# Powers of the decay for q: eight doubling steps on VectorE, or two one-row products and one multiplication

## The chip, the cores and the metric

One core of a Trainium2 chip runs the whole program. The metric is the device time of one execution in microseconds (us). TensorE (PE) has a granted clock: 1.00 in the profile's columns is 2.4 GHz, 0.50 is 1.2 GHz. The other engines in the tables are VectorE (DVE), ScalarE (ACT), GpSimd (POOL) and SyncE (SP), which here only issues loads.

## The reference

Three layers in a row, all in fp32, for batch 2 and 768 tokens of 512 features:

```
# 1. linear attention, 8 heads of 64, one decay lam per head, in blocks with a carried state
intra = (q k^T * lam^(i-j) for i >= j) v
inter = (q * lam^(i+1)) state
state = lam^block * state + (k * lam^(block-1-j))^T v
out   = intra + inter
# 2. routed experts: 8 experts, 512 -> 1024 -> 512, one expert per token
#    (argmax of the logits, or the previous token's expert), scaled by the softmax
# 3. channel mix: xk, xr = mixes of y with the token before;
#    out = sigmoid(xr w_r) * (relu(xk w_k)^2 w_v)
```

The kernel's blocks of the attention are 128 tokens, so that there are 6 per batch and 12 in all ("tiles" t = 0 to 11). What the change touches is the factor `lam^(i+1)` by which q is scaled before its product with the carried state.

## The kernel before, in words

Each engine runs a program written out by hand; order between engines is by semaphores that one engine raises and another waits for. Within an engine, the order of the text is the order of the work.

The attention stage goes over the 12 tiles. Per tile, PE does `scores` (k^T q for 8 heads, L941), `update` (the state's new part, L955), `within_chunk` (L973), `from_state` (scaled q by the old state, L985), and, for the tile before, `x_logits` (L993) and `x_transposes` (L1000). `scores` runs one tile ahead. The tiles 0 and 6 begin a batch and have no state, so that for them `from_state` is left out.

DVE prepares the decay table once (`decay`, a scan, L648: `decay[j, a, h, i]` is lam^(i-j) for i >= j, with the two heads of a pair under a = 0 and 1), multiplies the scores by it (`decayed_scores`, writes AT, L665, two instructions per tile), keeps the state (`old_state`, `new_state`, L676 to L688), scales q (`scale_q`, writes qsT, L671) and copies logits (L693). The powers that `scale_q` needs lie in `qscale` [128 partitions, 4 pairs, 128 positions]; partitions 0 to 63 hold one head of each pair and 64 to 127 the other. `q_powers` builds them in tile 0's turn by one copy and seven multiplications that double the length, each waiting for the one before. `scale_q(1)` stands behind it, and `from_state(1)` on PE waits for `scale_q(1)`.

POOL scales k for the state's update (`decayed_k`, writes kdec, L383) and, from tile 3 on, makes the low halves of the first expert's weights (L390); ACT makes their high halves (L456), copies PE's results out (L461, L466) and issues the stores of x. SP issues all loads into rings of four tiles: the load of q and k of tile t waits for the scores and the scaled q of tile t - 4 (L293 to L302).

Behind the attention stand the routing (a chain of short steps on DVE, PE and POOL), the experts (PE) and the channel mix (PE). PE's bank `psX`, into which the change writes, is first used by `x_transposes(0)`.

Of the kernel before, what the change touches and what calls it, by code (L numbers as in the profile page):

```python
# [25 lines left out]
ALU = mybir.AluOpType  # L26
# [8 lines left out]
P = 128  # L35


def mixer_kernel(nc, qk, kv, lam2, w_gl, w1, w2, mu, w_k, w_v, w_r, out):
    B, S, D = out.shape
    DH = 64  # L40
# [4 lines left out]
    NT = B * NC  # L45
    N = B * S
    KD, KF = D // P, F // P
    HP = H // 2
# [15 lines left out]
    with ctx:  # L64
        def sb(name, shape, dt=F32):
            return ctx.enter_context(nc.sbuf_tensor(name, shape, dt))
# [4 lines left out]
        def sem(name):  # L71
            return ctx.enter_context(nc.semaphore(name))
# [24 lines left out]
        def lay(at, end, *wanted):  # L97

            got = []
            for w in wanted:  # L100
                tensor, at = placed((at + 31) // 32 * 32, *w)
                got.append(tensor)
            assert at <= end, (at, end)
            return got
# [15 lines left out]
        dstate, decay = a_bufs[-2:]  # L120
# [7 lines left out]
        qscale, zrows = lay(TEMP, TEMP + 7168, ("qscale", [P, HP, P]), ("zrows", [P, D]))  # L128
# [25 lines left out]
        lam_sb = sb("lam_sb", [P, 3 * HP])  # L154
# [37 lines left out]
        psQ, psK, psS0, psS1, psO, psU, psX, psL = bank  # L192
# [5 lines left out]


        names = ("lam_in decay_done ident_rows_done ident_done zeros_done wg_in"  # L200
                 " mu_in omu_done qs_done scores_ps AT_done kdec_done update_ps"
                 " dstate_done state_done o_ps keep_done xT_done x_ps x_stored logits_ps logits_done"
                 " iotas_done dve_step code_done code_ps run_done run_ps onehot_done upto_done place_ps exp_in exp_done"
                 " row_done value_done slot_row_done col_hit_done slot_col_done slots_ps slots_done x_slots_done y_slots_done num_done"
# [4 lines left out]
        s = {n: sem("s_" + n) for n in names.split()}  # L209
# [9 lines left out]
        def flat(ap):  # L219
            return ap.rearrange("p a b -> p (a b)")  # L220

        def by(ap, n):

            return ap.rearrange("p (a b) -> p a b", a=n)
# [34 lines left out]
        def has_state(t):  # L259
            return t % NC > 0  # L260

        def hands_on(t):
            return t % NC < NC - 1
# [359 lines left out]
        def _(dve):  # L623
            steps = [0]

            def link(ins):

                steps[0] += 1
                ins.then_inc(s["dve_step"], 1)
                dve.wait_ge(s["dve_step"], steps[0])  # L630
# [19 lines left out]

            def q_powers():

                link(dve.tensor_copy(qscale[:, :, 0:1], lam_sb[:, 0:HP].unsqueeze(2)))
                n = 1
                while n < P:
                    link(dve.tensor_tensor(qscale[:, :, n:2 * n], qscale[:, :, 0:n],
                                           qscale[:, :, n - 1:n].to_broadcast([P, HP, n]), ALU.mult))
                    n *= 2

            def decayed_scores(t):  # L660
                for a in range(2):
                    dve.wait_ge(s["scores_ps"], t * 2 + a + 1)
                    if t >= 2:
                        dve.wait_ge(s["o_ps"], t - 1)
                    dve.tensor_tensor(AT[t % 2][:, a, :, :], by(psS[a][:, :], HP), decay[:, a, :, :], ALU.mult).then_inc(s["AT_done"], 1)  # L665

            def scale_q(t):
                if t >= 2:
                    dve.wait_ge(s["o_ps"], t - 1)
                dve.wait_ge(qk_in[t % RING], 16 * (t // RING) + 16)  # L670
                dve.tensor_tensor(qsT[t % 2], qk_sb[t % RING][:, 0, :, :], qscale, ALU.mult).then_inc(s["qs_done"], 1)  # L671

            def old_state(t):
                u = nth_update(t)
                dve.wait_ge(s["state_done"], u)
                dve.tensor_tensor(dstate, state[(u - 1) % 2], qscale[:, :, P - 1:P].to_broadcast([P, HP, DH]), ALU.mult).then_inc(s["dstate_done"], 1)  # L676
                dve.wait_ge(s["dstate_done"], nth_update(t) - t // NC)

            def new_state(t):
                u = nth_update(t)  # L680
                dve.wait_ge(s["update_ps"], u + 1)
                if t >= 1:
                    dve.wait_ge(s["o_ps"], t)
                added = by(psU[:, 0:HP * DH], HP)
                if has_state(t):
                    ins = dve.tensor_tensor(state[u % 2], added, dstate, ALU.add)
                else:
                    ins = dve.tensor_copy(state[u % 2], added)  # L688
                ins.then_inc(s["state_done"], 1)

            def logits_copy(t):
                dve.wait_ge(s["logits_ps"], t + 1)
                dve.tensor_copy(logits[:, t, :], psL[:, 0:E + 1]).then_inc(s["logits_done"], 1)  # L693

            dve.wait_ge(s["decay_done"], 2)
            decayed_scores(0)
            for t in range(NT):
                if t + 1 < NT:
                    decayed_scores(t + 1)
                if hands_on(t):  # L700
                    if has_state(t):
                        old_state(t)
                    new_state(t)
                if t == 0:
                    q_powers()
                if t + 1 < NT and has_state(t + 1):
                    scale_q(t + 1)
                if t > 0:
                    logits_copy(t - 1)
# [212 lines left out]
        def _(pe):  # L922
# [10 lines left out]
            def scores(t):  # L933
                pe.wait_ge(qk_in[t % RING], 16 * (t // RING) + 16)
                if t >= 1:
                    pe.wait_ge(s["AT_done"], 2 * t)
                qT, kT = (qk_sb[t % RING][:, i, :, :] for i in range(2))
                for pair in range(HP):
                    for a in range(2):
                        r = slice(DH * a, DH * (a + 1))  # L940
                        mm = pe.matmul(psS[a][:, pair * P:(pair + 1) * P], lhsT=kT[r, pair, :], rhs=qT[r, pair, :],  # L941
                                       start=True, stop=True)
                        if pair == HP - 1:
                            mm.then_inc(s["scores_ps"], 1)
# [51 lines left out]
            def x_transposes(t):  # L996
                if t >= 1:
                    pe.wait_ge(s["keep_done"], FIRST + t)
                for a in range(KD):
                    mm = pe.transpose(psX[:, a * P:(a + 1) * P], xT[t % 2][:, a, :], ident[:, :])  # L1000
                mm.then_inc(s["x_ps"], 1)

            scores(0)
            pe.wait_ge(s["wg_in"], 16)
            for t in range(NT):
                if t + 1 < NT:
                    scores(t + 1)
                if hands_on(t):
                    update(t)
                within_chunk(t)  # L1010
                if has_state(t):
                    from_state(t)
                if t > 0:
                    x_logits(t - 1)
                    x_transposes(t - 1)
            x_logits(NT - 1)
            x_transposes(NT - 1)

            pe.wait_ge(s["keep_done"], FIRST + NT)
# [6 lines left out]
                      start=True, stop=True).then_inc(s["run_ps"], 1)  # L1026
# [7 lines left out]
            for n in range(NT):  # L1034
# [3 lines left out]
                mm = pe.matmul(psS0[:, 0:COLS], lhsT=slot_row[:, n, :], rhs=slot_col[:, n, :], start=(n == 0), stop=(n == NT - 1))  # L1038
# [79 lines left out]
            def k_product(f, c):  # L1118

                return three_products(bank[f % 4][:, 0:HB], [w[:, c, f * P:(f + 1) * P] for w in wk_parts],  # L1120
                                      [x[:, c, :] for x in (xkh, xkl)], start=(c == 0), stop=(c == KD - 1))
# [32 lines left out]
            for c in range(KD):  # L1154
                pe.wait_ge(s["mixl_done"], c + 1)
                for f in range(4):
                    mm = k_product(f, c)
# [65 lines left out]
```

## Time and profile before

| | us |
|---|---|
| median of 3 runs | 464.5 |
| lowest, highest | 461.63, 465.8 |
| profiled execution, its own time | 460.99 |
| its span in the profile | 459.2 |
| attention stage in it, to the last copy of x (L466) | 0 to about 63 |
| routing | about 63 to 85 |
| experts | about 85 to 274 |
| channel mix | about 277 to the end |

The profiled execution lies 3.5 us below the median of the runs, and the runs themselves lie 4.2 us apart. The page's first part gives PE 94% of the span, DVE 56%, ACT 42% and POOL 20%; its 40 slices of 11.5 us show DMA moving 406 to 409 GB/s in the second to the fifth.

### The profile page before, as it was taken

How to read it: one execution, taken by the hardware profiler on the slowest of the kernel's cores; microseconds unless marked ns; L12 is line 12 of the kernel's file. 1: busy time of each engine (PE TensorE's matmuls, PEld its weight loads, DVE VectorE, ACT ScalarE, POOL GpSimd, SP SyncE). 2: the span in 40 equal slices, each digit the busy share in tenths (PEclk: the TensorE clock that was granted, in tenths of full speed). 3: DMA queues.
4: the chain of work that ended last, by engine and by line, in shares of the span. 5: the costliest groups of instructions: out<-in, count | busy, mean ns of one | idle time of the engine just before them, and what ended most of it. 6: DMA issues, size and time to landing. Idle time of an engine off the chain costs nothing.

```text
span 459.2 us, 8437 instructions
## 1 busy us (share of the span) xinstructions
PE 433.8 (94%) x3031; PEld 389.8 (85%) x3032; DVE 259.2 (56%) x413; ACT 194.3 (42%) x318; POOL 93.7 (20%) x103
## 2 busy tenths in 40 slices
PE   6999986799999999999999975999999999999997
PEld 6788876799999999989898954998898899889985
DVE  5787947636566565657574745964445254534401
ACT  1345420618181818181817143865337154633400
POOL 6167804203232222222232320000000000000000
PEclk9999976999999999999999995999999999999999
DMA  8999950452929292919194408000000010000001
GB/s 300 406 409 409 407 206 22 147 202 87 369 84 374 70 381 67 399 51 394 53 365 177 149 24 290 7 1 23 25 24 0 30 38 0 23 23 23 1 23 46
DMA packets 27417, 70.37 MB, mean 153 GB/s; under 512 B 3136, under 2 KB 3136, under 8 KB 27392
## 3 DMA queue, kind: packets, MB, share of 16 engines
q1 hardware_dynamic: 22416, 57.68, 33.7%
q0 software_dynamic: 2816, 9.18, 5.4%
q10 hardware_dynamic: 2160, 3.18, 1.9%
q8 instruction: 16, 0.26, 0.2%
q14 instruction: 9, 0.07, 0.1%
HBM read 59.27 MB, written 10.75 MB: 152 GB/s over the span
## 4 chain that ended last, share of the span: by engine, by line
PE 88%; POOL 3%; DVE 3%; DMA 2%; issue 2%; ACT 1%; SPq 0%; POOLq 0%; DVEq 0%
PE bank L1045 25%; PE bank L1047 25%; PE bank L1046 25%; PE bank L993 2%; PE bank L941 2%; PE bank L929 2%; PE bank L1056 2%; POOL wl L390 2%; PE bank L973 1%; PE bank L1115 1%; PE bank L985 1%; PE bank L1000 1%; DMA keep<-y_dram 1%; PE bank L955 1%; POOL slot_col L409 1%
## 5 line engine op out<-in xcount | busy, mean ns | idle before, releaser
L1045 PE MATMUL bank<-xh,wh 128*128 128x256 f32 x256 | 72.5, 283 | 2.4 <-issue 2.4
L804 DVE TENSOR_TENSOR wl<-raw,wh 128x1024 fp32r<-128x1024 f32 x64 | 73.4, 1218 | 1.5 <-ACT wh L499 1.5
L1046 PE MATMUL bank<-xl,wh 128*128 128x256 f32 x256 | 72.5, 283 | 0.0
L1047 PE MATMUL bank<-xh,wl 128*128 128x256 f32 x256 | 72.5, 283 | 0.0
L499 ACT ACTIVATE wh<-raw 128x1024 fp32r<-128x1024 f32 x64 | 61.7, 1054 | 1.5 <-issue 1.1
L1045 PEld LDWEIGHTS bank<-xh,wh 128*128 128x128 f32 x256 | 49.1, 192 | 3.0 <-issue 2.7
L1045 PE MATMUL bank<-wh,hh 128*128 128x512 f32 x128 | 50.6, 396 | 0.0
L1046 PE MATMUL bank<-wl,hh 128*128 128x512 f32 x128 | 50.0, 390 | 0.0
L1047 PE MATMUL bank<-wh,hl 128*128 128x512 f32 x128 | 49.9, 390 | 0.0
L1046 PEld LDWEIGHTS bank<-xl,wh 128*128 128x128 f32 x256 | 49.1, 192 | 0.3
L1047 PEld LDWEIGHTS bank<-xh,wl 128*128 128x128 f32 x256 | 49.1, 192 | 0.0
L799 DVE COPY y_sb<-bank 128x512 f32<-128x512 f32 x16 | 11.1, 692 | 65.9 <-PE bank L1047 65.9
L1045 PE MATMUL bank<-xkh,wh 128*128 128x384 f32 x128 | 43.4, 339 | 0.0
L1047 PE MATMUL bank<-xkh,wl 128*128 128x384 f32 x128 | 43.0, 336 | 0.0
L1046 PE MATMUL bank<-xkl,wh 128*128 128x384 f32 x128 | 43.0, 336 | 0.0
L440 POOL DMA_INDIRECT y_dram<-y_sb,y_slots x16 | 16.9, 1058 | 127.4 <-DVE y_sb L799 127.4
L495 ACT ACTIVATE hh<-bank 128x512 fp32r<-128x512 f32 x32 | 19.1, 596 | 53.4 <-PE bank L1047 52.7
L1045 PE MATMUL bank<-wh,kkh 128*128 128x512 f32 x96 | 37.4, 390 | 0.0
L1046 PE MATMUL bank<-wl,kkh 128*128 128x512 f32 x96 | 37.4, 389 | 0.0
L1047 PE MATMUL bank<-wh,kkl 128*128 128x512 f32 x96 | 37.4, 389 | 0.0
L874 DVE TENSOR_TENSOR kk<-kk 128x384 f32<-128x384 f32 x32 | 17.7, 557 | 32.0 <-ACT kk L575 32.0
L490 ACT ACTIVATE xh<-bank 128x512 fp32r<-128x512 f32 x18 | 9.9, 595 | 60.6 <-PE bank L1056 60.6
(162 smaller groups left out, 820.7 us busy)
## 6 DMA issues: line engine op xcount, KB each, us to landing
raw<-in_w_dram SPq DMA_DIRECT2D x64, 512.0 KB, 6.6
qk_sb<-in_qk_dram SPq DMA_DIRECT2D x12, 512.0 KB, 10.0
kv_sb<-in_kv_dram SPq DMA_DIRECT2D x12, 512.0 KB, 9.8
x_dram<-keep ACTq DMA_DIRECT2D x12, 256.0 KB, 6.3
keep<-y_dram SPq DMA_DIRECT2D x12, 256.0 KB, 5.0
out_dram<-o_sb SPq DMA_DIRECT2D x12, 256.0 KB, 2.0
raw<-in_w_k_dram SPq DMA_DIRECT2D x4, 512.0 KB, 10.3
raw<-in_w_v_dram SPq DMA_DIRECT2D x4, 512.0 KB, 7.8
```

Source lines behind the costliest of these rows:

```text
L390: pool.tensor_tensor(out=parts[0][1][:, c, :], in0=raw[:, c, :], in1=parts[0][0][:, c, :].bitcast(F32), op=ALU.subtract).then_inc(s["first ...
L440: pool.indirect_dma_start(out=y_dram[:, :], out_offset=bass.IndirectOffsetOnAxis(ap=y_slots[:, a:a + 1], axis=0), in_=y_sb[a], in_offset=N ...
L490: act.activation(xh[:, :, a * P:(a + 1) * P], by(psT[a][:, :], KD), ACT.Copy).then_inc(s["xh_done"], 1)
L495: act.activation(hh[:, 2 * f:2 * f + 2, :], by(psH[f][:, :], 2), ACT.Relu).then_inc(s["hh_done"], 1)
L499: act.activation(parts[1 - p][0][:, c, :], raw[:, c, :], ACT.Copy).then_inc(s["part_h"], 1)
L799: dve.tensor_copy(y_sb[a], psY[a][:, :]).then_inc(s["y_done"], 1)
L804: dve.tensor_tensor(parts[1 - p][1][:, c, :], raw[:, c, :], parts[1 - p][0][:, c, :].bitcast(F32), ALU.subtract).then_inc(s["part_l"], 1)
L874: dve.tensor_tensor(kk[f % KK], kk[f % KK], kk[f % KK], ALU.mult).then_inc(s["kk_done"], 1)
L929: pe.transpose(spare[:, 0:P], ident[:, :], ident[:, :])
L1045: pe.matmul(ps, lhsT=a_high, rhs=b_high, start=start, stop=False)
L1046: pe.matmul(ps, lhsT=a_high, rhs=b_low, start=False, stop=False)
L1047: return pe.matmul(ps, lhsT=a_low, rhs=b_high, start=False, stop=stop)
```

## The change

The powers are no longer built by doubling. Row 0 of the decay table (partition 0, j = 0) holds lam^i for all positions i of all heads. PE spreads this row by two products with a contract dimension of 1: the stationary operand is one element of the table that equals 1 (lam^0), repeated 64 times, and the moving operand is the row's 512 values for a = 0 and for a = 1. They write the halves of `psX` (partitions 0 to 63 and 64 to 127). The two products stand behind `scores(0)`, and wait for the table. DVE then makes `qscale` by one multiplication of `psX` with lam, behind the decayed scores of tile 0 and ahead of those of tile 1, and waits for its own end. `scale_q(1)` moves from behind the first state's copy (`new_state(0)`) to the place ahead of it. `x_transposes(0)` waits until DVE has read `psX`.

```
+++ after
@@ DVE
             def q_powers():
-                link(dve.tensor_copy(qscale[:, :, 0:1], lam_sb[:, 0:HP].unsqueeze(2)))
-                n = 1
-                while n < P:
-                    link(dve.tensor_tensor(qscale[:, :, n:2 * n], qscale[:, :, 0:n],
-                                           qscale[:, :, n - 1:n].to_broadcast([P, HP, n]), ALU.mult))
-                    n *= 2
+                dve.wait_ge(s["powers_ps"], 1)
+                dve.tensor_tensor(qscale, by(psX[:, :], HP), lam_sb[:, 0:HP].unsqueeze(2).to_broadcast([P, HP, P]), ALU.mult).then_inc(s["powers_done"], 1)
+                dve.wait_ge(s["powers_done"], 1)
...
             decayed_scores(0)
+            q_powers()
             for t in range(NT):
                 if t + 1 < NT:
                     decayed_scores(t + 1)
+                if t == 0:
+                    scale_q(1)
                 if hands_on(t):
                     if has_state(t):
                         old_state(t)
                     new_state(t)
-                if t == 0:
-                    q_powers()
-                if t + 1 < NT and has_state(t + 1):
+                if t > 0 and t + 1 < NT and has_state(t + 1):
                     scale_q(t + 1)
@@ PE
             def x_transposes(t):
                 if t >= 1:
                     pe.wait_ge(s["keep_done"], FIRST + t)
+                else:
+                    pe.wait_ge(s["powers_done"], 1)
...
             scores(0)
+            pe.wait_ge(s["decay_done"], 2)
+            one = decay[0:1, 0, 0, 0:1].to_broadcast([1, DH])
+            for a in range(2):
+                mm = pe.matmul(psX[DH * a:DH * (a + 1), :], lhsT=one, rhs=flat(decay[0:1, a, :, :]), start=True, stop=True)
+            mm.then_inc(s["powers_ps"], 1)
             pe.wait_ge(s["wg_in"], 16)
```

## Rows read from the trace of the kernel before

**Rows 1.** The page's part 4: shares of the chain that ended last, by engine.

```profile
PE 88%; POOL 3%; DVE 3%; DMA 2%; issue 2%; ACT 1%; SPq 0%; POOLq 0%; DVEq 0%
```

**Rows 2.** The chain over one tile of the attention: start us, us, what.

```profile
16.88 1.09 PE bank L941 x16
17.97 0.61 PE bank L955 x16
18.58 0.88 PE bank L973 x16
19.46 0.60 PE bank L985 x16
20.06 0.99 PE bank L993 x8
21.05 0.49 PE bank L1000 x4
```

**Rows 3.** Waits by engine and line to 66 us: us in total, times, longest.

```profile
POOL wl L390 <- ACT wh L456: 15.8, 8, 7.6
ACT keep L466 <- PE bank L1000: 9.5, 12, 0.8
```

**Rows 4.** The chain from 5 to 17 us, where the first tiles start.

```profile
6.90 1.30 DVE AT L665 x2
...
8.33 1.18 PE bank L941 x16
9.52 1.27 DVE AT L665 x2
10.79 0.33 DVE state L688
...
11.84 1.07 DVE qscale L656
...
13.98 0.70 DVE qsT L671
```

**Rows 5.** Timeline of PE, 4 to 18 us: start, us, instruction, [idle before <- releaser].

```profile
5.63 1.16 PE L941 MATMUL bank<-qk_sb 64*128 64x128 f32 x16
...
12.03 0.69 PE L955 MATMUL bank<-kv_sb,kdec 128*64 128x64 f32 x16
12.54 1.04 PE L973 MATMUL bank<-AT,kv_sb 128*64 128x128 f32 x16
14.73 0.67 PE L985 MATMUL bank<-qsT,state 64*64 64x128 f32 x16 [1.15 <-DVE qsT L671]
```

**Rows 6.** DVE's groups to 63 us, by shape: x count | busy us, mean ns.

```profile
L665 DVE TENSOR_TENSOR AT<-bank,decay 128x512 f32<-128x512 f32 x24 | 15.5, 686 | 7.2 <-PE bank L941 7.2
...
L656 DVE TENSOR_TENSOR qscale<-qscale 128x32 f32<-128x32 f32 x1 | 1.1, 1061 | 0.0
...
L656 DVE TENSOR_TENSOR qscale<-qscale 128x64 f32<-128x64 f32 x1 | 0.2, 226 | 0.0
```

**Rows 7.** Timeline of SP, then of PE: tile 8's load of q and k, and its scores.

```profile
27.37 0.33 SPq L268 DMA_DIRECT2D qk_sb<-in_qk_dram  x1
...
39.03 1.16 PE L941 MATMUL bank<-qk_sb 64*128 64x128 f32 x16
```

**Rows 8.** DMA issues from 27.3 to 27.8 us: KB, us from issue to landing.

```profile
qk_sb<-in_qk_dram SPq DMA_DIRECT2D x1, 512.0 KB, 10.3
```

**Rows 9.** Timeline of POOL, 9 to 28 us.

```profile
11.80 1.05 POOL L383 TENSOR_TENSOR kdec<-kv_sb,decay 128x512 f32<-128x512 f32 x1 [0.25 <-DMA kv_sb<-in_kv_dram]
14.46 1.13 POOL L383 TENSOR_TENSOR kdec<-kv_sb,decay 128x512 f32<-128x512 f32 x1 [1.61 <-DMA kv_sb<-in_kv_dram]
```

**Rows 10.** Stretches: us; busy of PE, PEld, DVE, ACT, POOL; granted clock, DMA share, GB/s.

```profile
5.60:8.30 2.70, 1.20 (x17) 0.97 (x16) 1.43 (x3) 0.00 (x0) 1.06 (x1) 1.00 0.98 358
64.00:70.00 6.00, 5.50 (x28) 4.91 (x27) 2.44 (x11) 0.28 (x1) 0.00 (x0) 0.50 0.12 45
...
84.00:98.00 14.00, 12.41 (x100) 12.28 (x101) 9.29 (x10) 8.07 (x10) 2.65 (x3) 1.00 0.75 254
```

More of the change, by code:

```diff
@@ L200, in mixer_kernel @@
         names = ("lam_in decay_done ident_rows_done ident_done zeros_done wg_in"
-                 " mu_in omu_done qs_done scores_ps AT_done kdec_done update_ps"
+                 " mu_in omu_done powers_ps powers_done qs_done scores_ps AT_done kdec_done update_ps"
                  " dstate_done state_done o_ps keep_done xT_done x_ps x_stored logits_ps logits_done"
```

## The prediction

> **What bounds the kernel now.** I read the chain that ended last first. Most of it is PE [rows 1], so an edit on DVE can count only where PE waits for DVE. Next the chain inside the attention stage, where the edit lies. Over one tile in steady state PE's six steps follow each other without a gap [rows 2]: 1.09 + 0.61 + 0.88 + 0.60 + 0.99 + 0.49 = 4.66 us, the pace of a tile. Between 26 and 41 us the chain also passes ACT and POOL, but these are followers: POOL's low weights wait for ACT's high ones, and ACT's copies wait for PE's transposes [rows 3]. Whatever brings PE forward at the stage's start should therefore come through as a shift of all that follows.
>
> The start is different. There the chain alternates between PE and DVE [rows 4]: the decayed scores of tile 0, scores of tile 1, decayed scores of tile 1, the first state's copy, then the eight steps of the powers, then the scaling of q. Only then does PE go on. The timeline of PE says what that costs: ahead of its first product with a state (L985, at 14.73) it was idle for 1.15 us, released by qsT [rows 5]. That idle time is all that the edit can win by itself; DVE's long gap of work elsewhere is not on the chain.
>
> **What is removed.** The state's copy ends at 10.79 + 0.33 = 11.12, and the scaling of q begins at 13.98 [rows 4]: 2.86 us of doubling steps leave DVE. One of them, 32 elements long, took 1061 ns where the next, twice as long, took 226 [rows 6]; I come back to it.
>
> **What is added on PE.** Two fp32 products of one row by 64 columns, 512 values long, behind the scores of tile 0. The table is complete before these scores are, since the decayed scores follow them at once, so the added wait for it holds nothing. No row shows a contract dimension of one. The nearest are the products of the block (L973), also 64 columns wide with output halves that alternate: eight products of 128 values in 0.88 us [rows 2], or 0.11 us per 128, hence 8 x 0.11 = 0.88 us for both products here. The other end: if that row already has two halves running side by side and the new products do not, it is twice as much, 1.76 us. Below 0.88 nothing is gained, as this is cover. The scores of tile 0 start at 5.63 and take 1.16 [rows 5], so the products run from about 6.8 to 7.7, or to 8.6. The next scores start at 8.33, because they wait for the decayed scores of tile 0 [rows 4]. So the first value costs nothing, and the second delays the scores, and everything behind them, by some 0.3 us (8.6 + 0.05 for the release, less 8.33). The granted clock is 1.00 here [rows 10], so no other level enters. I take 0.88, the row with the same width and the same alternation, and keep 0.3 us of loss for the range.
>
> Against such products speaks the Trainium skill, TensorEngine Tiling (Array Packing), "Key Properties": a change of tiling mode drains TensorE, and this puts a third shape between two products of 64 rows. But one tile's chain passes through several tile shapes without a gap [rows 2], so by this trace a drain costs nothing to be seen; the same section says that tiles run independently, by which the two products would overlap and the time would be the lower of the two ends.
>
> **What is added on DVE.** One multiplication of a PSUM bank by a broadcast column into 512 elements. It has the form of the decayed scores (a bank and a tensor in SBUF, 512 elements): 686 ns [rows 6]; a spread of the column at no extra price is my reading, and at twice the price it would be 1.4 us. The decayed scores of tile 0 end at 6.90 + 1.30 = 8.20 and those of tile 1 start at 9.52, waiting for PE's scores [rows 4]: 1.32 us of idle DVE. 0.69 us and a release of some 0.05 fit; twice that overruns by 0.1. Queued behind the new wait on DVE stands all the rest, the decayed scores of tile 1 first; it becomes due at 7.7 (8.6), so it binds only in the second case, and there PE's scores are late by as much already. If the cover were gone, the price would be 0.7 us. The wait in the first transposes is for something done 7 us earlier: nothing.
>
> **What is moved.** The scaling of q, 0.70 us [rows 4], now stands ahead of the first state's copy. The decayed scores of tile 1 end at 9.52 + 1.27 = 10.79; scaling to 11.5, copy to 11.5 + 0.33 = 11.82. PE's update of tile 1 waits for that copy; it started at 12.03, behind the scores of tile 2 [rows 5], so 0.2 us of cover is left, thin but there. From the same queue the scaled q also lets SP load tile 5's q and k, which goes out some 3 us earlier: no loss.
>
> **The sum.** PE's products of tile 1 (L973) start at 12.54 and take 1.04 [rows 5], to 13.58; by then scaled q (11.5) and state (11.8) are there. L985 starts at 13.58, not 14.73: 1.15 us, and that is the whole gain. Behind it DVE is free from 11.8 on, so that the decayed scores of tile 2 and its state no longer lag. What is late next is the loads. Tile 8's q and k, the tightest of those reloaded, land at 27.37 + 10.3 = 37.67 [rows 7, 8]; its scores start at 39.03 [rows 7], and would start at 37.88. 0.2 us is left, if the landing does not come forward with the kernel. 460.99 - 1.15 = 459.8 for the profiled execution; the runs' median lies 3.5 us above it, so that my time is 464.5 - 1.15 = 463.3.
>
> **Rivals.** (1) The loads take over. DMA is busy throughout this stage, so landings may stay where they are, while the stores of x, which follow PE, move ahead. One store of 256 KB at the slices' 409 GB/s is 0.64 us; if tile 8's load comes after one more of them, its scores wait 0.64 - 0.21 = 0.43 us, and 0.7 us of gain is left: 463.8. For it: the margin. Against: the load is itself issued earlier, since it waits for scaled q of tile 4.
>
> (2) The scaling of q is caught behind POOL: slower. The step of 1061 ns began at 11.84, just after POOL had begun the scaled k of tile 2 (11.80 for 1.05 [rows 9]), and ended with it at 12.9: two DVE inputs in SBUF stood still while POOL worked. The other way round, POOL's next one began at 14.46, while DVE scaled q from 13.98 for 0.70, and was the longer one with 1.13 against 1.05 [rows 9]. Scaling q now falls at 10.8 to 11.5, just ahead of POOL's 11.80. If it began after 11.80, it would run from 12.9 to 13.6, the state's copy to 13.9, the update (0.61) and the block's products (0.88) behind that [rows 2], and L985 would start at 15.4: 0.7 us slower than before, 465.2. It decides from the point where the added products end after 9.3 us, that is where they take 2.4 us (9.3 + 0.05 + 1.19 + 1.27 = 11.8). My two ends lie below that, and the clock is 1.00.
> The rule for this is in the Trainium skill, SBUF — State Buffer, "SBUF: two separate sides": DVE with two SBUF inputs and GpSimd share a port pair, and whoever starts first keeps it for the whole instruction. The trace agrees (1061 ns [rows 6]); by it the new multiplication, which reads PSUM, is safe and the moved scaling is the one exposed.
>
> (3) The clock. In the routing PE ran at 0.50 (64 to 70 us), but the experts begin at 1.00 [rows 10]. If the shift or chance let them begin at 0.50 for as long as those 6 us, half of that is lost: +3 - 1.15 = 1.9 us slower, 466.4. Against: all of the routing moves together by the same 1.15 us. The spread of the runs (4.2 us) shows that something of this size goes on in any case.
>
> (4) The gap on DVE is not free or the products delay the scores, so that the change does not do what it says: with both bad ends, 0.3 + 0.1 lost, 0.7 us of gain, which only narrows the forecast.
>
> **How the numbers follow.** Forecast (gain of 0.7 to 1.15, with the bad ends of rival 4): 0.62, at 463.3. Loads: 0.16, at 463.8. POOL: 0.08, at 465.2. Clock: 0.11, at 466.4; 0.03 for what I don't see. Without the spread of the runs the range would be 463.3 to 465.2. The spread is larger than the change, so it sets the range: downward from the profiled execution, 459.8; upward the highest run, 465.8, less little, and part of the clock case: 466.0. A measurement of this kernel can tell about 1% (4.6 us) from no change; no case reaches that, so "within 1%" gets 0.93, and the two sides share what chance is left, a little more on the side of the forecast.
>
> **What the new profile would show.** L985's first start near 13.6 without idle before it for qsT; two groups on the new line of 512 values ending before 8.3; one multiplication into qscale of about 0.69 us within 8.2 to 9.5; the decayed scores of tile 1 still at 9.5; scaled q before POOL's scaled k of tile 2; the last copy of x (L466) 1.15 us earlier, and the gap at tile 8 closed or not. I would be wrong if the scores of tile 1 started after 8.7, if the update of tile 1 waited for the state, or if the stage's end moved by less than the first L985.

## The result, and the profile after

| | before | changed |
|---|---|---|
| median, 16 runs each | 462.53 us | 458.96 us |
| lowest to highest | 459.97 to 465.8 | 457.64 to 464.0 |
| ratio | | 0.9932, 95% interval 0.9903 to 0.996 |
| profiled execution (span) | 460.99 (459.2) | 457.64 (455.9) |

The change makes the kernel faster by 3.6 us between the medians, three times what its step was said to be worth. The step itself comes almost to the letter. PE's timeline of the changed kernel, where the first tiles start:

```profile
5.67 1.40 PE L939 MATMUL bank<-qk_sb 64*128 64x128 f32 x16
7.00 1.07 PE L1007 MATMUL bank<-decay 1*64 1x512 f32 x4
8.61 1.16 PE L939 MATMUL bank<-qk_sb 64*128 64x128 f32 x16 [0.54 <-DVE AT L662]
...
12.89 1.05 PE L971 MATMUL bank<-AT,kv_sb 128*64 128x128 f32 x16
13.86 0.67 PE L983 MATMUL bank<-qsT,state 64*64 64x128 f32 x16
```

The product with the state (L983, L985 before) stands right behind L971, and the idle time of [rows 5] is gone. It starts 0.87 us earlier and not 1.15, because the scores of tile 0 took 1.40 us here against 1.16 and started 0.04 later. The two one-row products took 1.07 us together. DVE's timeline:

```profile
7.17 1.29 DVE L662 TENSOR_TENSOR AT<-bank,decay 128x512 f32<-128x512 f32 x2 [1.46 <-PE bank L939]
8.38 0.68 DVE L654 TENSOR_TENSOR qscale<-bank,lam_sb 128x512 f32<-128x512 f32 x1
9.85 1.29 DVE L662 TENSOR_TENSOR AT<-bank,decay 128x512 f32<-128x512 f32 x2 [0.78 <-PE bank L939]
11.05 0.68 DVE L668 TENSOR_TENSOR qsT<-qk_sb,qscale 128x512 f32<-128x512 f32 x1
11.65 0.41 DVE L685 COPY state<-bank 128x256 f32<-128x256 f32 x1
```

The new multiplication lies in DVE's idle time and leaves 0.78 us of it. At the stage's end the last copy of x, in the chain of before and then of after:

```profile
62.70 0.61 ACT keep L466
```

```profile
61.84 0.60 ACT keep L466
```

That is 0.86 us, so that the shift of 0.87 came through the stage whole. The spans differ by 3.3 us. The rest is behind the attention, and the stretches of [rows 10] say in which column to look, that of the granted clock. After:

```profile
64.00:70.00 6.00, 3.24 (x26) 2.66 (x26) 4.83 (x16) 0.00 (x0) 1.28 (x1) 1.00 0.01 4
```

The granted clock between 64 and 70 us is 1.00 where it was 0.50. From the last copy of x to the experts' first product there are 21.15 us (61.84 to 82.99), against 22.89 before (62.70 to 85.59). The remaining 0.7 us is in the channel mix, at whose start the clock was at 0.50 for 10.2 us here (from 272.4) and for 13.7 us before (from 275.2). So the first question was whether the clock differs by chance or by the change.

### The profile page after: what moved, and what is told of

Its sections match the earlier page's. It is cut to its first block, busy times and chain, and to the rows that moved or that the text cites. A ratio compares the mean times of both kernels' runs of the same rounds, so it can differ in the third digit from the quotient of the medians.

```text
span 455.9 us, 8438 instructions
## 1 busy us (share of the span) xinstructions
PE 430.9 (95%) x3035; PEld 386.3 (85%) x3036; DVE 257.4 (56%) x406; ACT 194.2 (43%) x318; POOL 94.1 (21%) x103
## 4 chain that ended last, share of the span: by engine, by line
PE 88%; POOL 3%; DMA 2%; issue 2%; DVE 2%; ACT 1%; SPq 0%; POOLq 0%; DVEq 0%; ACTq 0%
PE bank L1050 25%; PE bank L1051 25%; PE bank L1052 25%; PE bank L939 2%; PE bank L991 2%; PE bank L971 2%; PE bank L1061 2%; POOL wl L390 2%; PE bank L953 1%; PE bank L927 1%; PE bank L983 1%; DMA keep<-y_dram 1%; PE bank L1000 1%; POOL slot_col L409 1%; DMA x_tok<-x_dram,slots 1%
## 6 DMA issues: line engine op xcount, KB each, us to landing
qk_sb<-in_qk_dram SPq DMA_DIRECT2D x12, 512.0 KB, 11.7
raw<-in_w_k_dram SPq DMA_DIRECT2D x4, 512.0 KB, 10.2
```

## The experiments

Each kernel was run beside the kernel before on the same chip. Means are over all executions of a kernel, worked out from their list; "long" counts those over 463.5 us. Single executions of one kernel lie up to 7 us apart, so that means are needed beside one profile. The five sets ran on five chips; the mean of before lay between 462.70 and 463.34 us on them. A "low stretch" is a time in which the granted clock was 0.50. The theories in the order in which they came: A, the shift is all and the clock is chance; B, the changed work holds the clock of the routing up; C, the products win by filling the first gap (behind the scores of tile 0); D, the change wins by closing the second gap (ahead of the first product with a state), behind which the clock falls; E, being earlier also avoids low stretches further on.

| kernel | runs | mean | long | ratio to before, 95% |
|---|---|---|---|---|
| before, five sets (beside r1 to r16) | 130 | 463.15 | 57 | 1 |
| changed (first result and r1) | 28 | 459.46 | 1 | 0.9932; 0.9914 (0.9879 to 0.995) |
| r2 products, no move | 9 | 459.14 | 0 | 0.9908 (0.9869 to 0.9946) |
| r3 doubling in gaps | 12 | 461.05 | 4 | 0.995 (0.9909 to 0.9992) |
| r4 changed, 1.1 us late | 12 | 461.65 | 1 | 0.9972 (0.9935 to 1.001) |
| r6 before, first gap filled | 12 | 463.25 | 4 | 1.0001 (0.9965 to 1.0037) |
| r7 r3, first gap filled | 12 | 460.03 | 0 | 0.9929 (0.9896 to 0.9962) |
| r9 before, second gap filled | 12 | 461.25 | 0 | 0.9955 (0.9927 to 0.9983) |
| r10 changed, doubling put back | 12 | 463.23 | 6 | 0.9989 (0.9953 to 1.0024) |
| r11 r2, 40 transposes ahead of the mix | 12 | 460.63 | 0 | 0.9938 (0.99 to 0.9975) |
| r12 changed, 1.1 us late at the gap | 12 | 462.05 | 0 | 0.9984 (0.9955 to 1.0013) |
| r13 r2, routing filled | 6 | 458.77 | 0 | 0.9896 (0.9849 to 0.9943) |
| r14 before, routing filled | 12 | 461.91 | 1 | 0.9975 (0.994 to 1.001) |
| r15 r9, routing filled | 12 | 460.15 | 0 | 0.992 (0.9888 to 0.9952) |
| r16 changed, 0.5 us late | 12 | 460.07 | 0 | 0.9933 (0.9903 to 0.9963) |

**The changed kernel again (r1)**, no edit.

> The changed kernel as it is, a second time. Theory A (shift): the change brings PE's first product with a state (L983) 1.15 us forward and the rest follows; what the first result has beyond that (3.2 us between the means) came from where the stretches at the low clock fell in those executions. Then this time the means differ by about 1.15 us (ratio 0.9975), the profile again has L983 near 13.6 to 13.9 and the last copy of x 0.9 to 1.15 us ahead of before, and the clock between 63 and 71 us may be at either level. Theory B (clock): the changed work itself keeps the clock of the routing high; then the mean is again 3 us or more ahead (ratio 0.993) and the clock between 63 and 71 us is again 1.00.

4.05 us under before in the mean (463.16 in that set), so theory A's 1.15 falls. Yet its profile shows what rival 2 feared, the scaling of q caught behind POOL. DVE, POOL and PE in its timelines:

```profile
11.62 1.56 DVE L668 TENSOR_TENSOR qsT<-qk_sb,qscale 128x512 f32<-128x512 f32 x1
```

```profile
11.58 1.05 POOL L383 TENSOR_TENSOR kdec<-kv_sb,decay 128x512 f32<-128x512 f32 x1 [0.24 <-DMA kv_sb<-in_kv_dram]
```

```profile
13.66 0.69 PE L953 MATMUL bank<-kv_sb,kdec 128*64 128x64 f32 x16 [0.65 <-DVE state L685]
```

The scores of tile 0 had taken 1.97 us there, so that the scaling of q came up 0.04 us behind POOL and stood for 0.9 us; the state's copy behind it made PE wait 0.65 us. L983 started at 15.15, the last copy of x was at 63.12, later than in the profile of before, and the execution still took 459.43 us. The clock between 63 and 71 us was at 1.00 again, as theory B asked; r6 and r8 below answer it.

**Products without the move (r2).** `scale_q(1)` behind `new_state(0)` again:

```
-                if t == 0:
-                    scale_q(1)
...
-                if t > 0 and t + 1 < NT and has_state(t + 1):
+                if t + 1 < NT and has_state(t + 1):
```

> The powers by the two products and one multiplication, but scaling of q behind the first state's copy, as before. From the profile of after: decayed scores of tile 1 end at 11.05, copy to 11.4, scaled q at 12.1, and PE asks for it only at 13.86; so the move is worth nothing and the time is that of the changed kernel (ratio to it 1.000, whatever that itself is). If the move mattered, L981 (the product with the state) would start later than 13.9 by up to 0.4 us.

As expected: PE's product with the state has no idle time ahead of it.

```profile
13.42 0.67 PE L981 MATMUL bank<-qsT,state 64*64 64x128 f32 x16
```

The mean is that of r1 (459.14 and 459.11), so the move shows no gain. Without it the state's copy does not queue behind the scaling.

**The doubling in DVE's gaps (r3).** Four steps between the two scans, three behind the decayed scores of tile 0:

```
+                else:
+                    q_powers(1, 16)
                 dve.tensor_tensor_scan(flat(decay[:, a, :, :]), ...
...
             decayed_scores(0)
+            q_powers(16, P)
...
-                if t == 0:
-                    q_powers()
```

> The doubling steps kept, no products on PE: the copy and the first four doublings stand between the two scans of the decay table, the last three behind the decayed scores of tile 0. Theory A: the scaled q comes off PE's way as in the changed kernel; the scan ends some 0.9 us later (6.6 instead of 5.75), ahead of the first scores' end at 6.8; the last three steps (0.25 + 0.31 + 0.45 us) fit into DVE's 1.3 us of idle time. Product with the state 1.15 us forward, time 1.15 us under before (0.9975), the same as the changed kernel in the long run. Theory B in the form that the products on PE do it: only 1.15 us, while the changed kernel of the same set shows 3 us; in the form that an earlier end of the attention does it: 3 us here too.

2.1 us faster than before in the mean, with 4 long executions in 12. In its profile the gap ahead of the product with the state is closed, but the first one has grown:

```profile
9.51 2.07 PE L942 MATMUL bank<-qk_sb 64*128 64x128 f32 x16 [2.47 <-DVE AT L667]
```

These scores took 2.07 us where 1.16 is usual; the clock was at 0.50 from 9.6 to 13.0 us, behind 2.47 us of idle PE. A low clock behind a long idle time was the first hint.

**The changed kernel late, PE busy (r4).** `keep_warm(9)`, nine transposes of the identity on PE whose results nobody reads, behind the scores of tile 1:

```
                     scores(t + 1)
+                if t == 0:
+                    keep_warm(9)
                 if hands_on(t):
```

> The changed kernel with nine more transposes of the identity on PE behind the scores of tile 1 (no result depends on them): about 9 x 0.122 = 1.1 us, that is the shift is given back while products, multiplication and move stay. Theory A: the time of before within 0.3 us (ratio 1.000), last copy of x again at 62.6 to 62.9. Theory B by the products or the denser work on PE: still some 2 us under before (0.9955).

The whole shift is given back, and the mean is still 1.5 us under before, though not clear of noise (ratio 0.9972, 0.9935 to 1.001). The profile of r4 also warns against reading every low stretch as the mark of a long gap:

```profile
7.23 1.07 PE L1007 MATMUL bank<-decay 1*64 1x512 f32 x4 [0.44 <-DVE decay L648]
8.64 1.84 PE L939 MATMUL bank<-qk_sb 64*128 64x128 f32 x16 [0.34 <-DVE AT L662]
10.41 2.12 PE L927 MATMUL bank<-ident 128*128 128x128 f32 x9
```

The clock was at 0.50 from 8.9 to 12.4 us here, behind idle times of only 0.44 and 0.34 us, and L983 started at 16.54, 1.8 us later than in the profile of before. The 0.44 us are the wait for the decay table, which binds in this execution.

**Profiles of the kernel before (r5, r8)**, no edit.

> The kernel before, profiled again. The 32 executions of before in the last set fall into two groups: 14 or so near 460 to 462 us with a mean granted clock of 0.970 to 0.978, and 17 near 464 to 466 with 0.958 to 0.971; the changed kernel has 3 of 28 executions as slow as 0.963. Theory A (shift, the clock by chance): nothing but chance parts them, and the low stretches of this profile lie anywhere. Theory C (filled gap): before's slow group has a low stretch of its own at the attention's start (6 to 20 us), where PE idles behind the first scores and ahead of the first product with a state. If this execution is of the slow group, C expects a low stretch there, A does not care.

> The kernel before once more, one look: as r5; by either theory about half of such looks fall into the slow group. C expects low stretches before 20 us in the slow ones and none in the fast ones.

They took 465.04 and 462.88 us, and both have a low stretch behind the gap ahead of L985 that the profile on record had not. PE's timeline of r8:

```profile
16.40 0.67 PE L985 MATMUL bank<-qsT,state 64*64 64x128 f32 x16 [1.86 <-DVE qsT L671]
...
17.91 1.08 PE L1000 MATMUL bank<-ident,xT 128*128 128x128 f32 x4
18.92 2.08 PE L941 MATMUL bank<-qk_sb 64*128 64x128 f32 x16
20.93 0.86 PE L955 MATMUL bank<-kv_sb,kdec 128*64 128x64 f32 x16
```

Its stretches:

```profile
15.00:18.00 3.00, 1.60 (x25) 1.43 (x26) 2.96 (x5) 0.66 (x2) 0.80 (x1) 0.99 1.04 408
18.00:21.00 3.00, 3.00 (x23) 2.45 (x24) 1.01 (x3) 0.60 (x1) 0.00 (x0) 0.50 1.03 419
```

The idle time is 1.86 us here: DVE's scaling of q was itself caught behind POOL (1.43 us instead of 0.69). Then the clock is at 0.50 from 17.9 to 21.4 us, with PE fully busy. The three steps took 1.08 + 2.08 + 0.86 instead of 0.63 + 1.16 + 0.69 us, that is 1.5 us lost, in a stage where PE sets the pace. r5 shows the same behind the gap:

```profile
16.25 0.67 PE L985 MATMUL bank<-qsT,state 64*64 64x128 f32 x16 [1.06 <-DVE qsT L671]
...
18.32 1.88 PE L941 MATMUL bank<-qk_sb 64*128 64x128 f32 x16
```

It has a low stretch from 8.3 to 11.7 as well, behind the first gap.

**Which gap (r6, r7).** Nine transposes behind the scores of tile 0, where the two products stand in the changed kernel, in before (r6) and in r3 (r7):

```
             scores(0)
+            keep_warm(9)
             pe.wait_ge(s["wg_in"], 16)
```

> The kernel before, with nine transposes of the identity on PE behind the scores of tile 0 (no result depends on them), about 9 x 0.122 = 1.1 us, as long as the two products (1.07 us); the doubling stays where it is, so no shift. Theory A: the time of before (ratio 1.000). Theory C: the slow group becomes as rare as in the changed kernel (a fifth instead of a half), the mean falls by some 1.5 to 2 us (ratio about 0.996), and the mean clock rises from 0.969 to about 0.975.

> The doubling in DVE's gaps (as in r3) with the same nine transposes behind the scores of tile 0: the shift without the products, and the gap filled. Theory A: as r3 (461.05 in the mean, ratio 0.995 to before). Theory C: as the changed kernel or better: mean 459 to 459.5, ratio about 0.992, slow group a fifth or less.

Theory C falls for the kernel before: r6 changes nothing, and its profile again has the clock at 0.50 from 16.6 to 20.1 us, behind the second gap:

```profile
15.11 0.67 PE L985 MATMUL bank<-qsT,state 64*64 64x128 f32 x16 [1.16 <-DVE qsT L671]
...
17.64 2.08 PE L941 MATMUL bank<-qk_sb 64*128 64x128 f32 x16
```

For r3, whose second gap is closed, the mean falls by another 1.0 us when the first is filled (r7), which is within the errors of the two, and none of the 12 executions is long where 4 were. r7 is as fast as the changed kernel within the intervals, without products.

The profiles of r6 and r8 also answer theory B: with the work of before they keep the clock up in the routing until 74.7 and 76.0 us. In r11 and r16 below, which start as r2 and the changed kernel do, it falls at 62.7 and 62.8 us. So the place of the fall does not go with the changed work, and the 1.7 us that the first pair of profiles shows between the last copy of x and the experts go with where the clock fell in those two executions.

**The second gap alone (r9).** Before, with nine transposes ahead of the product with the state; nothing is earlier:

```
                 within_chunk(t)
+                if t == 1:
+                    keep_warm(9)
                 if has_state(t):
                     from_state(t)
```

> The kernel before, with nine transposes of the identity (about 1.1 us) on PE behind the products of tile 1, that is in the 1.15 us in which it idled ahead of the first product with a state; no shift, the doubling stays. Three of the four profiles with that gap show a low stretch of 3.4 us soon behind it (from 16.6 to 18.6 us on), none of the profiles without it has one there. Theory A (shift alone): the time of before, ratio 1.000. Theory D (the idle gap ahead of the first product with a state lets the clock fall behind it, and the change wins by closing it as well as by the shift): no low stretch between 14 and 23 us, mean 1.5 to 2 us under before (ratio about 0.996), mean clock from 0.970 to about 0.975, though nothing is earlier.

1.9 us faster by PE work that nobody needs, and no execution over 462.14 us. Lines of its timeline, and a stretch:

```profile
14.28 1.20 PE L929 MATMUL bank<-ident 128*128 128x128 f32 x9
16.23 0.67 PE L985 MATMUL bank<-qsT,state 64*64 64x128 f32 x16 [0.74 <-DVE qsT L671]
...
18.30 1.16 PE L941 MATMUL bank<-qk_sb 64*128 64x128 f32 x16
```

```profile
18.00:21.00 3.00, 3.00 (x56) 2.54 (x58) 2.34 (x6) 0.60 (x1) 0.00 (x0) 1.00 1.03 421
```

L985 is nearly as late as in r8, but the scores behind it take 1.16 us, not 2.08. Theory D forecast 1.5 to 2 us.

**The gap put back (r10).** The changed kernel, with the doubling at its old place into a spare tensor and the scaling of q behind it:

```
                     new_state(t)
+                if t == 0:
+                    doubling()
-                if t > 0 and t + 1 < NT and has_state(t + 1):
+                if t + 1 < NT and has_state(t + 1):
```

> The changed kernel with the eight doubling steps put back on DVE at their old place, into a spare tensor that nobody reads, and the scaling of q behind them: products and multiplication stay, PE idles again ahead of the first product with a state. Theory A and D: the time of before (ratio 1.000, 0.3 us more at most for the products); D adds that the low stretch behind the gap is there again in about three of four executions, and that the mean clock is 0.970 again, unlike in r4, where PE was late by the same time but busy (ratio 0.9972). If the products themselves held the clock: 0.996.

The time of before is back, with 6 long executions in 12, and so is the idle time:

```profile
14.46 0.67 PE L992 MATMUL bank<-qsT,state 64*64 64x128 f32 x16 [1.02 <-DVE qsT L677]
```

So the products win nothing in themselves. This profile has no low stretch close behind the gap. Of the six profiles with an open second gap (before, r5, r6, r8, r10, r14) four have one between 16.6 and 22 us, of the twelve others none. An open gap is thus often followed by a low stretch there, and not always.

**A candidate (r11).** r2, and `keep_warm(40, psS1)` ahead of the channel mix's transposes.

> The changed kernel without the move (r2), and forty transposes of the identity on PE behind the experts, where it idles some 8 us until the first rows come back; they are 40 x 0.122 = 4.9 us at the high clock. If they keep the clock from falling there (272 to 283 or 287 us in after and r1), the first transposes and products of the channel mix run at the high clock: the 15.0 to 15.2 us from the last copy of y to the first product of the mix become about 13, and the mean falls 1.5 to 2 us under r2 (ratio to before about 0.987). If the clock falls all the same, 40 x 0.235 = 9.4 us end later than the rows come, and it is 1 to 2 us slower than r2.

There is no gain. The forty transposes ended at 278.4, the first rows were transposed from 281.8 on, and the clock fell between them; in its stretches:

```profile
280.00:284.00 4.00, 1.97 (x8) 1.45 (x8) 0.49 (x1) 0.88 (x2) 0.00 (x0) 0.64 0.92 277
284.00:288.00 4.00, 3.10 (x14) 2.58 (x15) 2.92 (x6) 2.81 (x5) 0.00 (x0) 0.50 1.00 368
```

**The shift alone (r12, r16).** The lines of r9 in the changed kernel, with nine transposes (r12) and with four (r16).

> The changed kernel with nine transposes of the identity (about 1.1 us) on PE behind the products of tile 1, where r9 has them: the idle time is closed and the shift given back at the very place where the change wins it. So far the two kernels with a closed gap and no shift have means of 461.25 (r9) and 461.65 (r4), the changed kernel 459.5 over 28 executions, the kernel before 463.2 over 84. Theory D with a shift of its own length: 1.1 to 1.2 us over the changed kernel, 460.6 to 460.7 (ratio to before 0.9945). If being earlier is worth more than its length (through the clock further on): 461.2 to 461.7 as r9 and r4 (ratio 0.996). If closing the gap were worth nothing: 463.2 (1.000).

> The changed kernel with four transposes (0.49 us) where r12 has nine: half of the shift given back, the gap closed, the routing as it was. Theory E: between the changed kernel (459.5) and r12 (462.05), most likely by jumps of 1.5 us in single executions that meet a low stretch at the first experts: mean 460.3 to 461.2. A shift of its own length alone: 459.9 to 460.0.

r12 is 2.6 us above the changed kernel for 1.1 us of delay, r16 is 0.6 us above for 0.5. The first speaks for theory E, the second does not: r16 was to lie between 460.3 and 461.2, and its 460.07 is near what the length alone gives. By chance the profiles of after and r12 make a pair: in both the clock falls at 71.1 us, and r12's last copy of x is 1.14 us later (62.98). The stretches of after, then of r12:

```profile
71.00:74.00 3.00, 0.93 (x10) 0.94 (x10) 1.17 (x3) 0.00 (x0) 1.80 (x1) 0.51 0.00 0
...
84.70:88.20 3.50, 3.50 (x31) 3.50 (x31) 3.50 (x4) 3.50 (x5) 0.00 (x0) 1.00 0.88 246
```

```profile
71.00:74.00 3.00, 0.64 (x6) 0.45 (x6) 2.07 (x2) 0.00 (x0) 2.31 (x2) 0.51 0.00 0
...
84.70:88.20 3.50, 3.41 (x16) 3.42 (x17) 3.06 (x3) 3.50 (x5) 1.68 (x2) 0.51 0.69 165
```

In after the experts start at 82.99 and the clock stays up; in r12 they start at 84.79, and from 84.7 to 88.2 its row counts 16 matrix instructions where the other's counts 31. The 1.14 us are 1.8 at the experts' start, 3.3 at their end and 4.1 at the end of the span (455.9 and 460.0); the last part is in the channel mix, where the low stretch at its start lasted 10.2 us in after and 13.7 in r12. This pair fits theory E, that being late can cost a low stretch more. It is one pair, and the place at which the clock changes differs between executions of one kernel.

**The routing filled (r13 to r15).** PE's idle times in the routing filled by transposes, in r2, in before and in r9:

```
-            keep_warm(12, psO)
+            keep_warm(30, psO)
             for n in range(NT):
+                if n == NC:
+                    keep_warm(12, psO)
...
-            keep_warm(30, psO)
+            keep_warm(42, psO)
             x_unit_transposes(0)
+            keep_warm(12, psO)
```

> The changed kernel without the move (r2), with PE's idle times in the routing filled by transposes of the identity (30 instead of 12 behind the placing products, 12 between the two halves of the slots' products, 42 instead of 30 ahead of the fetched rows, 12 behind the first unit's transposes). Theory E: no low stretch between 62 and 95 us in the profile, no executions above 462, mean 458 to 458.5 (ratio to before 0.989 to 0.990). If the filling comes late (at the low clock 42 x 0.235 = 9.9 us instead of 5.1), 2 us slower than r2.

> The kernel before with the same filling in the routing; the gap ahead of the first product with a state stays open. Theory E: the stretches between 62 and 95 us go, and with them most of the executions above 464; what is left over r15 is the price of the early stretch (16 to 22 us) alone, about 1 us in the mean; mean 460.5 to 461 (ratio 0.995). If the clock further on isn't what made the shift worth more than its length: 462 to 463, ratio 0.999.

> r9 (the gap filled by nine transposes, no shift) with the same filling in the routing. Theory E: 1.15 to 1.3 us above r13, its length and no more: 459.2 to 459.7. Otherwise 1.8 to 2.6 us above r13.

The filling does its work. Stretches of r13:

```profile
62.00:71.00 9.00, 7.09 (x59) 6.00 (x58) 6.90 (x27) 0.88 (x2) 1.62 (x1) 1.00 0.17 64
71.00:80.00 9.00, 7.42 (x70) 6.77 (x70) 5.41 (x21) 0.35 (x1) 3.95 (x4) 1.00 0.22 61
```

None of the three profiles has a low stretch between 62 and 95 us. With that out of the way, r15 less r13 is 460.15 - 458.77 = 1.4 us for the shift (standard error 0.4), and r14 less r15 is 461.91 - 460.15 = 1.8 us for the open gap (0.5). One low stretch cost 1.5 us in r8 and stood in four of six profiles, which makes about 1.0 us on average; 1.8 is above that, but within two standard errors. All three means lie above theory E's forecasts (458.77, 461.91 and 460.15 against at most 458.5, 461 and 459.7), and r14 is not clear of before. The profiles of r14 and then of r15 show the low stretch and its absence:

```profile
16.23 0.67 PE L985 MATMUL bank<-qsT,state 64*64 64x128 f32 x16 [1.76 <-DVE qsT L671]
...
18.78 2.08 PE L941 MATMUL bank<-qk_sb 64*128 64x128 f32 x16
```

```profile
14.85 0.67 PE L985 MATMUL bank<-qsT,state 64*64 64x128 f32 x16
...
16.92 1.16 PE L941 MATMUL bank<-qk_sb 64*128 64x128 f32 x16
```

r13 has the lowest mean, and none of its six executions is over 460.13; against the changed kernel the intervals overlap, so it is not shown to be faster than that.

## Why the prediction was wrong

**The step that failed** is in the sum: "1.15 us, and that is the whole gain". That PE's idle time ahead of L985 is what the change removes was right. What failed is the worth of that time: it was counted at its own length in one profile, and the low clock behind it was put at nothing. The change gained 3.7 us between the means over all sets, and the runs split it as follows:

- Its length: 1.15 us in the profile on record, but 1.76 to 1.86 us in executions in which the scores of tile 0 were slow (2.01 and 2.08 us) and the scaling of q then met POOL (r8, r14). r15 against r13 measures 1.4 us.
- The low clock that follows the gap: r9 fills it without any shift and lies 1.9 us under before, r14 against r15 measures 1.8 us. r4 and r12 point the same way with 1.5 and 1.1 us under the mean of before over all sets, but neither is clear of noise (r12 is only 0.65 us under its own set's 462.70). r10 opens the gap again and loses this and the length together.
- Low stretches further on, in the routing and at the first experts, that a later kernel may meet more often. With the routing filled the mean of before is 1.2 us lower (r14) and that of r2 0.4 us (r13), neither clear of noise. 1.4 + 1.8 = 3.2 us are measured without this part; the remaining 0.5 us is no larger than the errors of the means, so that it stays open whether there is such a part at all. One pair of profiles (after and r12) fits it.

**The level** of the forecast was off as well. 463.3 was reckoned from 464.5, the median of three runs; over 16 runs the median of before was 462.53. Of the 4.3 us between the forecast and the measured 458.96, 2.0 are this level and 2.4 the gain. The lower end of the range, 459.8, was the profiled execution less 1.15, so that it carried the same mis-sized term.

**The clock** is where that step came from. "The granted clock is 1.00 here, so no other level enters" read one profile, which happened to have no low stretch at the start, as the rule. Rival 3 let the clock only cost, and only in the routing and the experts. The spread of 4.2 us between the runs, which I used for the range alone, was the sign that the clock falls in other places from execution to execution, and that what goes before its fall is worth looking for.

**The products** cost what I took, 1.07 us against 0.88, and nothing on the path: 7.00 to 8.07 lies ahead of the scores at 8.61. The time is near the lower end and far from 1.76. Their four instructions start in two pairs, at 7.00 and 7.48, each pair within 0.01 us, so that the two halves do run side by side. This agrees with the Trainium skill, TensorEngine Tiling (Array Packing), "Key Properties", by which tiles run independently. The drain that the same section names costs no more, by an estimate from these numbers, than what is over the 0.88, some 0.2 us, and none of it is on the path. The added wait for the table held nothing in the profile after, but 0.44 us in that of r4, whose table was late.

**The multiplication** took 0.68 us (0.69 expected), within DVE's idle time, so that rival 4 did not come. The move cost nothing in the first profile (the update at 12.37 did not wait), but won nothing either (r2).

**Rival 1** (loads) did not come: tile 8's scores began at 38.16, 0.87 us earlier than in [rows 7], and PE did not wait. The weight loads' line names the load as what came last, with the 0.17 us of idle time that stood there before too (then behind no wait):

```profile
38.16 0.97 PEld L939 LDWEIGHTS bank<-qk_sb 64*128 64x128 f32 x16 [0.17 <-DMA qk_sb<-in_qk_dram]
```

So the margin is all but used up. In the profile of r2, whose L981 started at 13.42, the scores of tile 4 waited 0.20 us for their load (at 20.43).

**Rival 2** (the scaling caught behind POOL) did come in r1, not through long products but through slow first scores. It cost PE 0.65 us of waiting, and came when its condition was met (a start just after POOL's). Its bound for the products should read 2.5 us instead of 2.4 (9.3 less 6.8), which changes nothing. The kernel before is exposed in a like way in its late executions (1.43 us in r5, r8 and r14), and the change was not slower for it.

## What to carry to other kernels

An idle time of the engine that sets the pace is worth its length and, where the clock falls behind it as here, the slow work after it: ask of each gap on TensorE what clock the next few microseconds had, in more than one profile. When runs of one kernel lie further apart than the change is worth, look at several profiles before sizing a term, and test by filling the gap with work that changes nothing else. A step that only moves work off an engine's path can be done in several ways (one-row products, or the same doubling in other gaps, r7), and here the two tie within the intervals, both with the same gap closed.

## What the runs showed of the hardware that I had not expected

The scores of tile 0 took 1.16 us in some profiles, 1.40 (after), 1.97 (r1) and 2.08 (r8, r13) in others, with 1.00 in the clock column each time; 2.08 is also what the same step takes at 0.50 (r8, 18.92). So the 1.00 in the column can't be trusted at the start of these profiles; the time of a step that is known at both levels tells more.

Behind 1.1 to 1.9 us of idle PE ahead of L985 stood a low stretch of 3.4 us in four of six profiles (r5, r6, r8, r14), and 1.2 us of needless transposes in that gap made the whole kernel 1.9 us faster (r9). In r4 a low stretch of the same length stood behind idle times of 0.44 and 0.34 us, so that the length of one gap does not decide it alone.

A copy on DVE was held behind POOL as well: in r8 the first step of the doubling, four elements per partition, took 1.01 us beside POOL's scaled k (11.92 for 1.05), against 0.16 in the profile of before:

```profile
11.99 1.01 DVE L653 COPY qscale<-lam_sb 128x4 f32<-128x4 f32 x1
```
